# Block-diagonal states for pairs of heads, and where the decay is applied

### What does this kernel compute?

```python
for t in range(S):                       # B, H, S, D = 4, 8, 768, 48
    cur = np.einsum('bhd,bhe->bhde', u[None] * kt, vt)
    y[:, :, t] = np.einsum('bhd,bhde->bhe', rt, state + cur)
    state = w[None, :, :, None] * state + np.einsum('bhd,bhe->bhde', kt, vt)
x = y as (B * S, H * D)                  # 3072 x 384
h = x @ w_in                             # d_ff = 2048
x = (np.maximum(h, 0.0) + alpha * np.minimum(h, 0.0)) @ w_out
h = x @ w_in2
out = (h * np.tanh(softplus(h))) @ w_out2
```

### What was edited?

The states of a pair of heads become one 128 x 128 matrix with the two 48 x 48 states on its diagonal and zeros elsewhere. So `attend` takes one matmul for a pair where it took two, and r is scaled once, where before it went into two zero-padded copies, one for each head. In the first stage the decay is a matmul with a diagonal matrix, accumulated in PSUM ahead of the chunk's own sums, and ScalarE copies the finished state out. In the later stages VectorE still does it, now in eight pieces of 48 x 48 where it took four of 112 x 48. Some tables and memsets of the start go.

```diff
-        state = sb("state", [P, HELD, PAIRS, D])
+        state = sb("state", [P, HELD, PAIRS, P])
+        state_decay = sb("state_decay", [P, PAIRS, P])
...
-                nc.gpsimd.tensor_tensor(r_state[0:ROWS, x], spread(rk_rows[0:ROWS, par, 0, pairs], 1, 2),
-                                        power_split[0:ROWS, :, pairs], ALU.mult).then_inc(rstate_done, 1)
+                nc.gpsimd.tensor_tensor(r_state[0:ROWS, x], rk_rows[0:ROWS, par, 0, pairs],
+                                        power[0:ROWS, pairs], ALU.mult).then_inc(rstate_done, 1)
...
 # VectorE, advance_state
                 for p in range(PAIRS):
-                    last = nc.vector.scalar_tensor_tensor(new[:, p], now[:, p], w_pow[0:ROWS, LEVELS, p:p + 1],
-                                                          bank[0:ROWS, CHUNK * p:CHUNK * p + D], ALU.mult, ALU.add)
+                    for q in range(2):
+                        own = slice(HALF * q, HALF * q + D)
+                        last = nc.vector.scalar_tensor_tensor(
+                            state[own, (c + 1) % HELD, p, own], state[own, c % HELD, p, own], w_pow[own, LEVELS, p:p + 1],
+                            by_pair(tok)[own, p, own], ALU.mult, ALU.add)
...
 # VectorE, first_tile
-                    if x == 0:
-                        advance_state(c, token_bank(0, c))
...
 # ScalarE, at the start and in first_tile (after copy_high of the chunk's first unit)
-            for q in range(2):
-                rows = slice(HALF * q, HALF * q + D)
-                act.wait_ge(zero_pool, 2)
-                nc.scalar.activation(power_split[rows, q], power[rows], ACT.Copy).then_inc(zero_act, 1)
+            act.wait_ge(s_masks, 2)
+            for p in range(PAIRS):
+                last = nc.scalar.activation(state_decay[0:ROWS, p], ident[0:ROWS], ACT.Copy,
+                                            scale=w_pow[0:ROWS, LEVELS, p:p + 1])
+            last.then_inc(decay_in, 1)
...
+            def advance_state(c):
+
+                act.wait_ge(summed, c + 1)
+                reached(act, av_done, PER_CHUNK * (c - 1))
+                nc.scalar.activation(state[0:ROWS, (c + 1) % HELD], by_pair(token_bank(0, c))[0:ROWS],
+                                     ACT.Copy).then_inc(state_done, 2)
...
 # TensorE, sum_state
+                carried = rep == 0 and c > 0
+                if carried:
+                    pe.wait_ge(decay_in, 1)
+                    pe.wait_ge(state_done, 2 * c)
                 for p in range(PAIRS):
+                    place = by_pair(token_bank(rep, c))[:, p]
+                    if carried:
+                        nc.tensor.matmul(place, state_decay[0:ROWS, p], state[0:ROWS, c % HELD, p], start=True, stop=False)
                     for q in range(2):
                         rows = slice(HALF * q, HALF * (q + 1))
                         h = 2 * p + q
-                        last = nc.tensor.matmul(token_bank(rep, c)[rows, CHUNK * p:CHUNK * p + D], k_state[:, c % 2, p, rows],
-                                                rkv_tok[:, c % 2, 2, D * h:D * (h + 1)], start=True, stop=True)
+                        last = nc.tensor.matmul(place[rows, HALF * q:HALF * q + D], k_state[:, c % 2, p, rows],
+                                                rkv_tok[:, c % 2, 2, D * h:D * (h + 1)], start=not carried, stop=True)
...
 # TensorE, attend
                     if not begins:
-                        for q, place in enumerate(places):
-                            nc.tensor.matmul(place, state[0:ROWS, c % HELD, p], r_state[0:ROWS, x, q, p % 2],
-                                             start=True, stop=False)
+                        nc.tensor.matmul(by_pair(bank)[0:ROWS, p], state[0:ROWS, c % HELD, p, 0:ROWS],
+                                         r_state[0:ROWS, x, p % 2], start=True, stop=False)
```

More of the change, by code:

```diff
@@ L109, in build @@
         q_size = k_size // 2
-        sizes = (k_size, q_size, 8 * CHUNK, 2 * PAIRS * P, 4 * PAIRS * CHUNK, 6 * FEATURES)
+        sizes = (k_size, q_size, 4 * CHUNK, 2 * PAIRS * P, 4 * PAIRS * CHUNK, 6 * FEATURES)
         arena = sb("arena", [P, sum(sizes)])
@@ L116, in build @@
         queries = queries.rearrange("p (x l n) -> p x l n", x=2, l=LEVELS - 1)
-        r_state = r_state.rearrange("p (x h a t) -> p x h a t", x=2, h=2, a=2)
+        r_state = r_state.rearrange("p (x a t) -> p x a t", x=2, a=2)
         k_state = k_state.rearrange("p (r a t) -> p r a t", r=2, a=PAIRS)
@@ L129, in build @@
         scores = sb("scores", [P, HELD, 2, 2, CHUNK])
-        state = sb("state", [P, HELD, PAIRS, D])
+        state = sb("state", [P, HELD, PAIRS, P])
+        state_decay = sb("state_decay", [P, PAIRS, P])
+        zero = sb("zero", [P, 1])
         y3 = sb("y3", [P, 2, 2, CHUNK], F32R)
         power = sb("power", [P, PAIRS, CHUNK])
-        power_split = sb("power_split", [P, 2, PAIRS, CHUNK])
         power_rev = sb("power_rev", [P, PAIRS, CHUNK])
@@ L173, in build @@
         tables_in = sem("tables_in")
+        decay_in = sem("decay_in")
         s_ptok = sem("s_ptok")
@@ L276, in picked_through, with by_pair @@
             return len(high_blocks(0)) * min(v + 1, FIRST) + len(high_blocks(1)) * max(v + 1 - FIRST, 0)
+        def by_pair(bank):
+            return bank.rearrange("p (a n) -> p a n", a=PAIRS)
         def token_bank(rep, c):
@@ L423, in _ @@
                                     compare_op=ALU.not_equal, fill=1.0).then_inc(s_masks, 1)
-            nc.gpsimd.memset(power_split[:], 0.0).then_inc(zero_pool, 1)
             def halve_masks(half):
@@ L494, in first_tile @@
                 products(1, 1, 1)
-                pool.wait_ge(zero_act, 3)
                 for c in range(1, CHUNKS_PER_TILE + 1):
@@ L559, in _ @@
             nc.vector.memset(w_pow[:], 0.0).then_inc(s_zero, 1)
-            nc.vector.memset(state[:], 0.0).then_inc(s_zero, 1)
+            nc.vector.memset(zero[:], 0.0).then_inc(s_zero, 1)
             for buf, value in ((half, 0.5), (shift, 0.5 * SEED_SCALE + SEED_SHIFT), (three_halves, 1.5),
@@ L579, in _ @@
                 dve.wait_ge(s_table, done)
-            def advance_state(c, bank):
-                now, new = state[0:ROWS, c % HELD], state[0:ROWS, (c + 1) % HELD]
+            def advance_state(c):
                 reached(dve, av_done, PER_CHUNK * (c - 1))
+                dve.wait_ge(state_done, 2 * c)
                 if ends_sequence(c):
-                    nc.vector.memset(new, 0.0).then_inc(state_done, 2)
+                    nc.vector.memset(state[0:ROWS, (c + 1) % HELD], 0.0).then_inc(state_done, 2)
                     return
@@ L711, in tile1 @@
                     if summing is not None:
-                        advance_state(summing, tok)
+                        advance_state(summing)
                     if ended is not None:
@@ L797, in _ @@
             act.wait_ge(s_zero, 2)
-            zeros = state[:].rearrange("p u a d -> p (u a d)")[:, 0:2 * CHUNK]
-            nc.scalar.activation(keys_flat.rearrange("p (a n) -> p a n", n=zeros.shape[1]),
-                                 spread(zeros, 1, k_size // zeros.shape[1]), ACT.Copy).then_inc(zero_act, 1)
+            nc.scalar.activation(keys_flat, zero[:].broadcast_to([P, k_size]), ACT.Copy).then_inc(zero_act, 1)
             act.wait_ge(s_table, 3 * (LEVELS - 1))
@@ L877, in first_tile @@
                 slot_before, slot_behind = {3: 1, 5: 2}, {0: 0, FIRST - 1: EARLY}
-                act.wait_ge(s_masks, 2)
                 for v in range(FIRST):
@@ L891, in first_tile @@
                     if x == 0:
+                        advance_state(c)
                         if c < CHUNKS_PER_TILE:
```

### Where does the old version spend its time?

How to read it: one execution, slowest core, us unless ns; L and a number is a source line. 1 busy time by engine, 2 the same in 40 slices (tenths; PEclk the granted TensorE clock), 3 DMA queues, 4 the chain that set the end, 5 groups by cost and what they waited for, 6 DMA issues and landing times.

```text
span 984.1 us, 24022 instructions
## 1 busy us (share of the span) xinstructions
PE 964.1 (98%) x9504; PEld 785.6 (80%) x9504; DVE 668.6 (68%) x1405; ACT 619.4 (63%) x1274; POOL 372.5 (38%) x664
## 2 busy tenths in 40 slices
PE   6989999999999999999999999999999999999998
PEld 4668778888888888888888888888888888888886
DVE  7897776666666666656653437877777777677775
ACT  6656565445545454555535658878777777787775
POOL 8987687666666676666501430000000000000000
PEclk7799999999999999999999999999999999999999
DMA  6344322111211121111004330000001000000000
GB/s 186 91 134 132 111 62 79 49 49 58 88 46 46 56 84 46 45 46 62 15 8 162 97 128 33 33 1 33 33 33 33 1 32 0 16 16 0 33 1 32
DMA packets 22313, 54.35 MB, mean 55 GB/s; under 512 B 4928, under 2 KB 10432, under 8 KB 22208
## 3 DMA queue, kind: packets, MB, share of 16 engines
q1 hardware_dynamic: 20384, 43.43, 14.8%
q10 hardware_dynamic: 1824, 9.49, 2.4%
HBM read 41.10 MB, written 9.44 MB: 51 GB/s over the span
## 4 chain that ended last, share of the span: by engine, by line
PE 89%; POOL 6%; issue 2%; DMA 1%; DVE 0%; SPq 0%; ACT 0%; POOLq 0%; DVEq 0%; ACTq 0%
PE acc L1038 39%; PE hid L1022 28%; PE lev L1022 10%; PE lev L1080 7%; PE tok L1103 2%; POOL arena L309 2%; PE tok L1097 2%; POOL arena L319 1%; POOL arena L459 1%; PE tok L1054 1%; DMA arena<-rk_t 1%; PE acc L996 1%; POOL arena L486 0%; POOL w_lo L465 0%; POOL ruk L472 0%
## 5 line engine op out<-in xcount | busy, mean ns | idle before, releaser
L1022 PE MATMUL hid<-x_parts,w_hi 128*128 128x512 f32 x864 | 290.2, 390 | 1.6 <-DMA x_parts<-y 0.9
L1038 PE MATMUL acc<-g_hi,w_hi 128*128 128x512 f32 x576 | 231.2, 401 | 0.0
L1038 PE MATMUL acc<-g_hi,w_lo 128*128 128x512 f32 x576 | 225.1, 391 | 0.0
L1022 PEld LDWEIGHTS hid<-x_parts,w_hi 128*128 128x128 f32 x864 | 162.3, 188 | 37.2 <-issue 2.6
L611 DVE COPY_PREDICATED scores<-mask,lev 64x128 f32<-64x128 int8 x420 | 149.7, 356 | 28.8 <-ACT scores L862 17.1
L1022 PE MATMUL hid<-x_parts,w_lo 128*128 128x512 f32 x432 | 168.5, 390 | 0.0
L1038 PE MATMUL acc<-g_lo,w_hi 128*128 128x512 f32 x576 | 162.4, 390 | 0.0
L701 DVE SCALAR_TENSOR_TENSOR hid<-relu_neg,neg_slope,hid 128x512 f32<-128x512 f32 x96 | 72.5, 755 | 124.8 <-ACT hid L907 124.4
L906 ACT ACTIVATE relu_neg<-hid 128x512 f32<-128x512 f32 x96 | 57.3, 596 | 157.2 <-PE hid L1022 155.2
L1038 PEld LDWEIGHTS acc<-g_hi,w_hi 128*128 128x128 f32 x576 | 108.2, 188 | 23.6 <-issue 0.2
L1038 PEld LDWEIGHTS acc<-g_lo,w_hi 128*128 128x128 f32 x576 | 108.2, 188 | 22.9
(11 more groups left out here) (95 smaller groups left out, 1349.1 us busy)
## 6 DMA issues: line engine op xcount, KB each, us to landing
w_raw<-weights SPq DMA_DIRECT2D x32, 384.0 KB, 3.4
arena<-rkv SPq DMA_DIRECT2D x24, 384.0 KB, 3.2
arena<-rk_t SPq DMA_DIRECT2D x48, 192.0 KB, 3.4
arena<-rkv SPq DMA_DIRECT2D x24, 192.0 KB, 2.6
x_dram<-result ACTq DMA_DIRECT2D x6, 768.0 KB, 3.7
arena<-x_dram SPq DMA_DIRECT2D x6, 768.0 KB, 4.3
out<-result ACTq DMA_DIRECT2D x6, 768.0 KB, 3.3
x_parts<-y SPq DMA_DIRECT2D x141, 16.0 KB, 1.8
```

The lines of the kernel that those rows point to most:

```text
L1022: last = nc.tensor.matmul(to[:, 0:TILE], w[:, j, kt * P:(kt + 1) * P], x[:, par, kt], start=x is x_hi and w is w_hi and kt == 0, stop=x is ...
L1038: last = nc.tensor.matmul(acc[d][:, 0:TILE], w[:, j, cols], g[:, j % RING], start=j == 0 and g is g_hi and w is w_hi, stop=j == STEPS - 1 ...
```

### How long did it take before?

| | |
|---|---|
| median of 3 runs | 987.1 us (986.12 to 987.58) |
| the profiled execution's own time | 985.91 us |
| its span in the profile | 984.1 us |
| busy, share of the span: TensorE / VectorE / ScalarE / GpSimd | 98% / 68% / 63% / 38% |
| busy in 20 to 30 us: TensorE / VectorE / ScalarE / GpSimd | 9.97 / 8.72 / 6.29 / 9.92 us, granted TensorE clock 0.60 |
| busy in 50 to 60 us | 8.54 / 9.50 / 5.45 / 9.92 us, clock 1.00 |
| busy in 240 to 450 us | 210.00 / 134.37 / 105.67 / 140.26 us, clock 1.00 |
| busy in 500 to 984 us | 479.20 / 325.46 / 351.42 / 24.03 us, clock 1.00 |

### What was predicted before the run?

TensorE was taken to bound the kernel from about 66 us, a loop through all engines before. Plus 1.8, minus 0.5 and minus 1.6 us gave about minus 0.3 us, so no change: 986.8 us, range 981.5 to 991.5 us.

### Did it help?

The edit cost 1.8% of the run time.

The changed kernel took 1003.22 us (median of 4 runs, 1002.62 to 1009.8) where the kernel before took 987.34 us on the same chip (median of 4). The ratio is 1.0175, with a 95% interval of 1.013 to 1.022. I had forecast 986.8 us and no change.

A forecast was written before the change was run, and what follows sets the result against it.

The forecast's parts named there:

- The merged matmul: Interleaved stage: one merged state product a pair costs 0.2 to 0.25 us, like two; zero counted, within 2 us in all.
- The way to the other side: Decay all paid at low clock, plus 3 us; width switching, plus 4; relief, less 1.5: 992.6 us; slower had 0.31.
- My worst case: The strongest case for a slower kernel, 992.6 us; slower by over 0.2% had chance 0.31.
- The decay on TensorE: First stage, chunks 1 to 4: four decay matmuls each, 1.8 or 1.0 us a chunk; plus 1.8 us up to 41 us.
- The relief of VectorE and GpSimd: First stage: minus 0.5 us by earlier first picks, then minus 1.6 us up to the stage's end.
- VectorE's doubled pieces: Interleaved stage: about 0.8 us more a chunk on VectorE, off the path because the engine is a third idle.

### Why was the prediction wrong?

**The main cause.** In the changed kernel a matmul over the whole width of the array (112 output features of a pair of heads) stands between matmuls that use halves of it (48 features of one head each), and one more change of width costs TensorE 0.15 to 0.17 us on average. A unit of attention (for each of two pairs of heads the product with the state, then the products of scores and v) had two such changes before (from the layers' whole products to the halved ones, and on to the next scores, whose matmuls use a quarter of the array each) and has four after. It went from 1.01 to 1.42 us, 0.29 us net of what the products ahead of it gained, in a stage where TensorE is always busy: 34 units with a state product, 10 us. In the trace the part in which attention and the first layer alternate went from 525.6 to 539.1 us. Putting only the merged matmul back as two halves brought that part to 528.9 us and the kernel from 1003.2 to 990.7 us. Putting the decay matmul of the first stage into halves as well brought it to 985.4 us, where the kernel before took 984.8 us on the same chip. So the two halvings give back the loss as a sum, but not term by term: the attention-only stage then ends 3.0 us sooner than before the change, and the alternating part is still 1.9 us longer.

**The merged matmul was forecast to cost about the same as the two halves, zero for the some 30 later units.** This is the step that failed; it measured 0.29 us a unit, 10 us. The forecast compared the time of the instruction alone and left out its neighbours. That time was right: with all matmuls of the unit made whole, the merged one took 0.22 us, as the two halves side by side do. Among halved ones the same instruction and its neighbours stood 0.31 to 0.41 us apart. The trace before already held hints: nine of the layers' products took 2.13 us ahead of a halved matmul and 2.05 us ahead of each other, and the halved ones stood 0.31 us and not 0.22 us from the quarters behind them. The Trainium skill, "TensorEngine Tiling (Array Packing)", section Key Properties, says that changing the tiling mode, not just the tile, drains TensorE. The traces here agree in so far as a change of width costs time (1.42 us a unit with two more changes, against 1.01 us); that a drain is what takes it, no run shows. The page gives no price.

**The way to the other side.** As the strongest way to a slower kernel I had named this switching, at 0.05 us a pair and 4 us in all. It is 0.15 us a pair net (0.29 us a unit), 10 us: the mechanism was right and its size a third of the true one. My worst case, 992.6 us, lay 10.6 us below the result.

**The decay on TensorE, forecast at 1.8 us a chunk at the half clock and 1.0 us at the full one.** Measured: 3.4 us at the half clock (a chunk's sums took 4.45 us, without decay 1.03 us) and 2.07 us at the full clock (2.68 less 0.61 us), twice the estimate, in the main by the same cause. Each of the four decay matmuls was whole and each pair's sums halved: nine changes of width a chunk where two are enough. Halved, the decay costs 0.87 us a chunk (1.48 less 0.61 us), less than I had put for it. I forecast about minus 0.3 us for the stage; it ended 3.9 us later, and 3.0 us sooner than before once the state products and the decay were halved.

**The relief of VectorE and GpSimd was forecast to shorten the first stage by 2.1 us in all.** It came at its size (GpSimd 735 ns where it took 1279 ns) and brought nothing, since TensorE, with its longer sums, had become the limit of the stage: from 50 to 60 us it was busy for 10.00 us, where it had 8.54 us before. Whether it paid once TensorE's share was cut again is not shown. The stage then ended 3.0 us sooner than before, but TensorE had stood for 2.14 us in it before the change and run at half clock behind that, and this alone may be the difference.

**VectorE's doubled pieces were forecast to add 0.8 us a chunk, off the path.** Both halves of this were off. Eight pieces of 48 x 48 take 2.21 us where four of 112 x 48 took 0.79 us, 1.4 us more, and at one chunk TensorE waited 1.60 us until just behind their end and lost its full clock for some microseconds behind it (0.72 granted from 112 to 124 us). With half of the pieces left out this wait was gone, the clock stayed at 1.00 and the kernel took 1001.2 us in place of 1003.2. The argument that VectorE is a third idle was an average over the stage; the wait falls into a stretch in which VectorE works without a gap, with ten picks of scores (3.85 us) and one operation of the layer right ahead of the pieces. With both matmuls halved, leaving the pieces out gained 0.5 us, within the spread, so this term depends on the rest of the timing.

**What stays open.** In some traces TensorE pauses for 0.7 to 2.1 us inside a run of matmuls with no wait of the program at that place: 2.14 us in the first stage before (its clock was at half behind it), 1.82 us at 121 us with both matmuls halved and half of the pieces left out. The profile calls it issue. Its cause was not tried; it may account for some microseconds between any two of these kernels, and so may the moment at which TensorE comes to its full clock in the first stage, which lay between 28 and 37 us in the traces. What the 1.9 us are that stay in the alternating part with both kinds of matmul halved was not settled either; a wait of 0.91 us behind VectorE's pieces, which the kernel before does not have, may be a part. Nor was it tried to put the whole matmuls of both pairs together ahead of the halved ones, which would leave fewer changes of width with the merged matmul kept.

### What carries over to other kernels?

A matmul's price on a full TensorE depends on the width of those beside it: count the changes between whole, halved and quartered tiles in program order before merging or splitting one, and take the distance between starts from a place in the trace with the same neighbours. Merging two half-width matmuls that already ran side by side saved no array time here (0.22 us either way), and it lost where the ones around stayed halved. When another engine's work is moved to TensorE, give it the shape of what stands around it.

### What did the runs show that I had not expected?

- One change of width costs 0.15 us (0.29 us a unit for two more changes) or 0.17 us (1.20 us a chunk for seven more) on average at the full clock, and 0.25 us at the half clock (1.72 us a chunk for seven more).
- Six whole fp32 matmuls of 128 columns (1.41 us with the last change) cost as much as two whole and four halved ones in alternation (1.42 us).
- VectorE's four pieces of 48 x 48 on the same partitions took 0.78 us, as long as four of 112 x 48 (0.79 us); eight that alternate between partitions 0 and 64 took 2.21 us, 276 ns a piece and not 198 ns. One piece alone takes much the same in all three (medians of 250, 258 and 264 ns), so the four overlap one another and the alternating ones do not. Why was not tried.
